# Expert stage: row chunks over three banks, later low parts, tokens as one weight, new quotas; attention fetches spread

**Profile.** How to read it: one execution, slowest core, us unless ns; L and a number is a source line. 1 busy time by engine, 2 the same in 40 slices (tenths; PEclk the granted TensorE clock), 3 DMA queues, 4 the chain that set the end, 5 groups by cost and what they waited for, 6 DMA issues and landing times. The chain is left out here.

```text
span 887.2 us, 16308 instructions
## 1 busy us (share of the span) xinstructions
PE 795.2 (90%) x5900; PEld 720.1 (81%) x5900; DVE 595.1 (67%) x1496; ACT 455.4 (51%) x1057; POOL 211.6 (24%) x258
## 2 busy tenths in 40 slices
PE   6888879999999999999999997268898898979995
PEld 4666669999989989989989986258798897979995
DVE  5987958767768777786786765778677667663121
ACT  5998957556456555555655552031525334343461
POOL 5563002422412431241251210010111111212211
PEclk9998989999999999999999998559899999989998
DMA  6988414467475565565555531286768676786960
GB/s 219 286 294 299 138 63 143 166 216 232 169 237 184 196 221 182 193 204 214 173 199 173 185 140 63 77 309 220 263 230 288 239 272 222 239 289 201 355 238 27
DMA packets 73865, 183.22 MB, mean 207 GB/s; under 512 B 7056, under 2 KB 26000, under 8 KB 73792
## 3 DMA queue, kind: packets, MB, share of 16 engines
q1 hardware_dynamic: 49648, 96.19, 30.8%
q0 software_dynamic: 24000, 85.73, 28.7%
q10 hardware_dynamic: 144, 0.31, 0.1%
HBM read 134.50 MB, written 47.71 MB: 205 GB/s over the span
## 5 line engine op out<-in xcount | busy, mean ns | idle before, releaser
L799 ACT ACTIVATE d_angle<-d_angle 128x384 f32<-128x384 f32 x96 | 50.5, 526 | 154.2 <-DVE d_angle L727 154.2
L663 PE MATMUL d_x<-k_w_hi,d_gh 128*128 128x512 f32 x288 | 113.9, 395 | 0.6 <-DVE d_gl L737 0.6
L665 PE MATMUL d_x<-k_w_lo,d_gh 128*128 128x512 f32 x288 | 113.6, 395 | 0.0
L664 PE MATMUL d_x<-k_w_hi,d_gl 128*128 128x512 f32 x288 | 113.5, 394 | 0.0
L723 DVE TENSOR_SCALAR d_turns<-d_h 128x384 int32<-128x384 f32 x96 | 53.3, 555 | 69.4 <-PE d_h L646 69.2
L599 POOL DMA_DIRECT2D w_low<-k_raw x64 | 36.5, 571 | 262.3 <-DVE k_raw L767 262.3
L737 DVE TENSOR_TENSOR d_gl<-d_angle,d_gh 128x384 fp32r<-128x384 f32 x96 | 68.5, 714 | 31.7 <-ACT d_gh L808 28.3
L646 PE MATMUL d_h<-k_xh,k_w_hi 128*128 128x384 f32 x384 | 83.9, 341 | 1.7 <-PEq L138 1.7
L1426 ACT ACTIVATE k_w_hi<-k_raw 128x1024 fp32r<-128x1024 f32 x64 | 67.3, 1052 | 33.3 <-DMA k_raw<-in_w 33.2
L646 PE MATMUL d_h<-k_xl,k_w_hi 128*128 128x384 f32 x384 | 83.3, 339 | 0.0
L646 PE MATMUL d_h<-k_xh,k_w_lo 128*128 128x384 f32 x384 | 83.3, 339 | 0.0
(11 more groups left out here) (194 smaller groups left out, 1796.2 us busy)
## 6 DMA issues: line engine op xcount, KB each, us to landing
k_raw<-in_w POOLq DMA_DIRECT2D x64, 512.0 KB, 5.0
w_low<-k_raw POOLq DMA_DIRECT2D x64, 512.0 KB, 3.0
k_raw<-in_w SPq DMA_DIRECT2D x64, 512.0 KB, 5.2
k_w_lo<-w_low SPq DMA_DIRECT2D x64, 512.0 KB, 6.4
a_v<-in_vW SPq DMA_DIRECT2D x16, 384.0 KB, 6.8
a_q<-in_qT SPq DMA_DIRECT2D x16, 288.0 KB, 3.5
x<-k_plain SPq DMA_DIRECT2D x16, 288.0 KB, 6.1
x_rows<-d_xs SPq DMA_DIRECT2D x18, 256.0 KB, 2.1
```

Of the source, the lines that this page charges most:

```text
L663: nc.tensor.matmul(ps_x[m][:], gh[f % GR][:, g], wh[1][:, w], start=f == 0, stop=False)
L664: nc.tensor.matmul(ps_x[m][:], gl[f % GR][:, g], wh[1][:, w], start=False, stop=False)
L665: last = nc.tensor.matmul(ps_x[m][:], gh[f % GR][:, g], wl[1][:, w], start=False, stop=f == FC - 1)
L799: nc.scalar.activation(angle[i][:], angle[i][:], ACT.Abs).then_inc(s_abs, 1)
```

**Starting point.**

| | before |
|---|---|
| median time | 885.14 us |
| profiled execution: time, span | 889.32 us, 887.2 us |
| PE, DVE, ACT, POOL busy | 795.2, 595.1, 455.4, 211.6 us |
| 550 to 580 us (routing alone): PE busy, PEclk | 6.95 of 30 us, 0.50 |
| 590 to 800 us (experts beside routing): PE busy, DVE busy, PEclk | 184.32, 142.91 of 210 us, 0.94 |
| 800 to 887 us (last experts): PE busy, PEclk | 78.15 of 87 us, 0.97 |

**Task.**

```python
# attention: B, H, S, D = 4, 8, 576, 64; half of the heads local (32 keys), half strided (every 32nd key)
scores = scale * q @ k.T;  attn = softmax(where(mask, scores, -1e9));  x = (attn @ v)  # -> [2304, 512]
# dense: d_ff = 2048
h = x @ w_in;  x = (h * cos(h)) @ w_out
# experts: N, D, E, F = 2304, 512, 8, 1024, capacity N // E = 288
logits = x @ w_gate
for idx in argsort(-logits.flatten()):            # best pair of token and expert first
    tok, e = idx // E, idx % E
    if assigned[tok] >= 0 or counts[e] >= cap: continue
    assigned[tok] = e; counts[e] += 1
for e in range(E):
    out[mask_e] = relu(x[mask_e] @ w1[e]) @ w2[e]
```

**Patch.** The row chunks of a later expert go to the banks `ps_x`, `ps_h[0]`, `ps_h[1]`, `ps_x`; only the last waits for a low part. `late` shifts VectorE's low parts back by four pieces from phase 2 on, and one call (`AMID`) stands between a phase's members and its remaining updates. `given` is now a table filled before the experts. A token's expert is kept as one number per token (`given`, `wanted`, `wants`) instead of a row of eight flags. Places of the rows in the list and all quotas are new. In attention the last two fetches of GpSimd wait for later pairs.

```diff
@@ -42,6 +42,7 @@
 IN_FLIGHT = 2
+PIECE_PAIRS, TILE_PAIR = (10, 13), 11

@@ -276,12 +277,15 @@
 
                 pool.wait_ge(s_x0[0], n + 2)
                 fetch(n + IN_FLIGHT)
-            for n in range(IN_PIECES + IN_FLIGHT, IN_PIECES + RAWS):
-                fetch(n)
             fill_tables(pool, tables, s_tab)
+            pool.wait_ge(s_x0[0], PIECE_PAIRS[0] + 2)
+            fetch(IN_PIECES + IN_FLIGHT)
+            pool.wait_ge(s_x0[0], TILE_PAIR + 2)
             for i in range(2):
                 pool.wait_ge(s_x0out[i], 8 * PAIRS + DMA_SEED)
             load_tile(pool, 0, 0, s_first)
+            pool.wait_ge(s_x0[0], PIECE_PAIRS[1] + 2)
+            fetch(IN_PIECES + IN_FLIGHT + 1)
             split_tile(pool, 0)
 
         def stream(slot):
...
@@ -888,14 +890,14 @@
         digits = sb("digits", [P, 1], f32)
         digit = sb("digit", [P, 1], f32)
         tied = sb("tied", [P, 1], f32)
-        passed = sb("passed", [P, NB], bf16)
+        cand = sb("cand", [P, NB, E], bf16)
+        wanted = sb("wanted", [P, NB], f32)
+        wants = sb("wants", [P, NB], f32)
         wsel = sb("wsel", [P, 1], f32)
         wstar = sb("wstar", [P, 1], f32)
-        closing = sb("closing", [P, E], f32)
         closed = sb("closed", [P, 1], f32)
         gone = sb("gone", [P, 1], f32)
-        fresh = sb("fresh", [P, NB, E], bf16)
-        prod = mark[:].bitcast(bf16).rearrange("p c e -> p (c e)").rearrange("p (a c e) -> p a c e", a=2, c=NB)
+        fresh = sb("fresh", [P, NB], f32)
         member = sb("member", [P, 2 * NB], bf16)
         running = sb("running", [P, 2 * NB], f32)
         rank = sb("rank", [P, 2 * NB], f32)
...
@@ -983,7 +985,7 @@
 
         def rows_bank(j, c):
 
-            return ps_x if j else ps_y[c]
+            return (ps_x, *ps_h, ps_x)[c] if j else ps_y[c]
 
         def back_bank(j, b):
 
@@ -1065,12 +1067,16 @@
 
             def rows(j, c):
                 if c == 0:
+                    if j:
+                        pe.wait_ge(s_xlo, DC * j)
                     pe.wait_ge(s_ids, E if j == LAST - 1 else j + 1)
                     pe.wait_ge(s_xg, 16 * SBN * (j + 1))
                     if j >= 2:
                         pe.wait_ge(s_ys, SBN * (j - 1))
-                if j:
-                    pe.wait_ge(s_xlo, DC * j + c)
+                if j and c in (1, 2):
+                    pe.wait_ge(s_hlo, F2C * (j - 1) + F2C - 2 + c)
+                if j and c == DC - 1:
+                    pe.wait_ge(s_xlo, DC * j + 1)
                 for b in range(SBN):
                     last = nc.tensor.transpose(rows_bank(j, c)[:, b * SB:(b + 1) * SB], xg[:, b, c * P:(c + 1) * P],
                                                identf[0:SB, 0:SB])
@@ -1293,9 +1299,11 @@
             def phase(k):
                 slot = 0
                 key, spare = keys2
-                step(V.tensor_tensor(cand, choice[:], over(free[:], E), ALU.mult))
+                late = LATE if k > 1 else 0
+                step(V.tensor_tensor(cand[:], choice[:], over(free[:], E), ALU.mult))
                 V.tensor_copy(crowd[:].rearrange("p c (r e) -> p c r e", e=E),
-                              cand.unsqueeze(2).to_broadcast([P, NB, P // E, E]))
+                              cand[:].unsqueeze(2).to_broadcast([P, NB, P // E, E]))
+                V.tensor_tensor(wanted[:], markmax[:], free[:], ALU.mult)
                 for r, n in enumerate(COUNTED):
                     if r == 0 or r == HIGH_ROUNDS:
                         V.tensor_tensor(above[:, :, 0:n], over(key[:], n), across(steps_t[r][:], n), ALU.is_ge)\
@@ -1308,12 +1316,12 @@
                                                ALU.subtract, ALU.is_ge).then_inc(s_above, 1)
                         step(V.tensor_scalar(spare[:], key[:], digit[:], float(QUAD), ALU.subtract, ALU.mult))
                         key, spare = spare, key
-                    low_parts(reach(k, slot))
+                    low_parts(reach(k, slot) - late)
                     slot += 1
                     if r == 0:
                         if k > 1:
                             owners()
-                        low_parts(reach(k, slot))
+                        low_parts(reach(k, slot) - late)
                         slot += 1
                     if r == 1 and k > 1:
                         numbers(k - 1)
@@ -1325,29 +1333,27 @@
                         step(V.scalar_tensor_tensor(spare[:], key[:], digit[:], lowf[:], ALU.subtract, ALU.add))
                         key, spare = spare, key
 
-                step(V.tensor_scalar(passed[:], key[:], digit[:], None, ALU.is_ge),
-                     V.tensor_scalar(wsel[:], digits[:], digit[:], w8col[:], ALU.is_equal, ALU.mult))
+                step(V.tensor_scalar(wsel[:], digits[:], digit[:], w8col[:], ALU.is_equal, ALU.mult),
+                     V.scalar_tensor_tensor(fresh[:], key[:], digit[:], wanted[:], ALU.is_ge, ALU.mult),
+                     V.tensor_scalar(tied[:], digit[:], -1.0, None, ALU.add))
                 step(most(wstar, wsel),
-                     V.tensor_tensor(fresh[:], cand, over(passed[:], E), ALU.mult),
+                     V.tensor_tensor(given[:], given[:], fresh[:], ALU.add),
                      V.scalar_tensor_tensor(reached_f[:, 0:n], upto[:], digit[:], ps_r[:, 0:n], ALU.is_equal, ALU.mult,
                                             accum_out=gone[:]))
                 V.tensor_scalar(expert_no[:, k:k + 1], wstar[0:1, :], -1.0, float(E), ALU.mult, ALU.add)\
                     .then_inc(s_eno, 1)
-                step(V.tensor_scalar(closing[:], w8[:], wstar[:], None, ALU.is_equal),
-                     V.tensor_tensor(given, given, fresh[:], ALU.add),
-                     V.tensor_scalar(tied[:], digit[:], -1.0, None, ALU.add))
-                step(V.tensor_tensor(prod.rearrange("p a b e -> p (a b) e"), takers[:].rearrange("p a b e -> p (a b) e"),
-                                     closing[:].unsqueeze(1).to_broadcast([P, 2 * NB, E]), ALU.mult),
-                     V.scalar_tensor_tensor(free[:], key[:], digit[:], free[:], ALU.is_lt, ALU.mult))
-                step(V.tensor_reduce(member[:], prod.rearrange("p a b e -> p (a b) e"), AX.X, ALU.max),
-                     V.tensor_scalar(shut[:], closing[:], -FAR, None, ALU.mult))
-                V.scalar_tensor_tensor(member[:, NB:2 * NB], key[:], tied[:], member[:, NB:2 * NB], ALU.is_equal, ALU.mult)\
+                step(V.tensor_scalar(wants[:], wanted[:], wstar[:], None, ALU.is_equal),
+                     V.tensor_scalar(member[:, 0:NB], given[:], wstar[:], None, ALU.is_equal))
+                V.scalar_tensor_tensor(member[:, NB:2 * NB], key[:], tied[:], wants[:], ALU.is_equal, ALU.mult)\
                     .then_inc(s_mem, 1)
+                low_parts(min(reach(k, slot) - late, reach(k, slot - 1) + AMID))
+                step(V.tensor_scalar(shut[:], w8[:], wstar[:], -FAR, ALU.is_equal, ALU.mult),
+                     V.scalar_tensor_tensor(free[:], key[:], digit[:], free[:], ALU.is_lt, ALU.mult),
+                     V.tensor_scalar(closed[:], w8col[:], wstar[:], FAR, ALU.is_equal, ALU.mult),
+                     V.scalar_tensor_tensor(open_[:], w8[:], wstar[:], open_[:], ALU.not_equal, ALU.mult))
                 step(V.tensor_tensor(logits[:], logits[:], across(shut[:], E), ALU.add),
-                     V.tensor_scalar(closed[:], w8col[:], wstar[:], FAR, ALU.is_equal, ALU.mult),
-                     V.tensor_tensor(open_[:], open_[:], closing[:], ALU.subtract))
-                step(V.scalar_tensor_tensor(places[:], places[:], gone[:], closed[:], ALU.subtract, ALU.max))
-                low_parts(reach(k, slot))
+                     V.scalar_tensor_tensor(places[:], places[:], gone[:], closed[:], ALU.subtract, ALU.max))
+                low_parts(reach(k, slot) - late)
                 if k == 0:
                     positions(k, True)
                     owners()
@@ -1355,24 +1361,23 @@
                     keys()
                 elif k < LAST - 1:
                     keys()
-                    low_parts(reach(k, slot) + 6)
+                    low_parts(reach(k, slot) + RANKED[0])
                 else:
-                    step(V.tensor_tensor(last_w[:], open_[0:1, :], w8[0:1, :], ALU.mult))
+                    step(V.tensor_tensor(last_w[:], open_[:], w8[:], ALU.mult))
                     step(V.tensor_reduce(last_sum[:], last_w[:], AX.X, ALU.add))
-                    V.tensor_scalar(expert_no[:, LAST:E], last_sum[:], -1.0, float(E), ALU.mult, ALU.add)\
+                    V.tensor_scalar(expert_no[:, LAST:E], last_sum[0:1, :], -1.0, float(E), ALU.mult, ALU.add)\
                         .then_inc(s_eno, 1)
                 if k:
                     positions(k, True)
                     if k < LAST - 1:
-                        low_parts(reach(k, slot) + 12)
+                        low_parts(reach(k, slot) + RANKED[1])
 
             dve.wait_ge(s_tab, N_TABLES)
             keys()
```

(27 more changed lines are left out.)

**Forecast.** TensorE was taken to set the pace where experts overlap with routing, busy 184 of 210 us. Waits, first closings, quotas and attention summed as 885.1 - 13 - 1.5 - 1.5 - 1 = 868 us, range 858 to 879.

**Effect.** New time over old: 0.9627, so faster.

The kernel after takes 854.04 us (median, 852.99 to 857.34) against 886.02 us for the kernel before in the same comparison: a ratio of 0.9627, interval 0.96 to 0.9655, so 32 us faster. 868 us was predicted, with a range from 858 to 879 us: the kernel got faster, as forecast, but by 32 us instead of 17.

What follows compares the result with a forecast made beforehand.

Steps and rivals of the forecast that it cites:

- the discount on the waits: Where experts overlap with routing: of TensorE's 11.0 + 4.9 + 3.2 us of waits, about 13 us come back, the rest stays.
- The first two closings: Closings of the first two routing phases: nothing overlaps with routing there, so the shorter closing counts in full, about 1.5 us.
- the new quotas of the third and last phases: Quotas of the third and last routing phases: the new ones are worth 1 to 2 us by estimate.
- the shorter closing is mostly hidden in later phases: Later routing phases: dropping product and reduction, 0.46 and 0.45 us per closing, about 0.2 us given back, is mostly hidden.
- Attention: at most 1 us: Attention: TensorE waited only 1.5 us in 115 for a late transfer, so spreading the fetches gives at most 1 us.
- The way to a slower kernel: Beside routing: later low parts hold hidden banks, 0.4 us per some 50 groups, 20 us, ending at 888 us; slower 0.06.

**Why the kernel got faster, and why by twice what was predicted.**

**The main cause.** At the end of each of the middle experts TensorE waited: for the gather of the next rows, for the low part of one chunk before it could turn the next one in the same bank, and, longest, 2.6 us in four of five, for the low part of the fourth chunk, which VectorE reached only after the closing of a routing phase. The change removes nearly all of this: the second to sixth expert take 32.0 to 32.8 us each instead of 34.7 to 38.5, together 24.6 of 34.4 us of span, and TensorE is busy for 40.00 of every 40 us from 640 to 760 us. It is the joint work of two parts, banks and order, neither of which does it alone. The three banks alone gave 4 us (882.6 us). The kernel after with the old order kept 14 us of its gain (872.2 us), with one bank none (887.0 us). With both, but the old routing entries, it took 857.9 us, and with everything 854.0 us. The new order brings all four low parts ahead of the closing; the banks let two chunks stand side by side in the list without a wait. In one bank each pair costs a trip over ScalarE and VectorE, 18.5 us of waits in 11 places. The new routing entries were not run by themselves in the kernel before.

**The first step that failed: the discount on the waits.** The prediction found 19.1 us of such waits, took back 13 and left 6 as smaller waits, since the shifted quotas would make TensorE meet routing elsewhere. Of the 19.1 us only 0.7 us for a gather and 1.3 us ahead of the first expert stayed, so the waits gave 17 us, 4 more than forecast. The fear was not baseless: two pieces of quota moved in the kernel before removed the largest wait and made a new one for the members, 5.1 us in six, so only 5 us were won. But the change moved all quotas together, with 18 pieces instead of 13 between the last count and the ranks, and beside the experts that wait came once, 1.4 us.

**The second, and the larger: a term for the clock was missing.** The waits were priced by their own length. In the kernel before the granted clock was 0.94 from 590 to 800 us and fell to half behind long waits; in the kernel after it is 1.00. Of three middle experts with the same waits the one whose wait left the clock alone took 36.9 us, the two others 38.3 and 38.5: about 1.5 us for each fall. The second to sixth expert have four falls, so the clock is about 6 of the 24.6 us. Their waits, those for the hidden layer's low parts included, went from 17.5 to 1.6 us, which makes 15.9; some 2 to 3 us stay unassigned. Another 2 us of clock, by estimate, lie in the first expert (below).

**Mis-sized: what lies ahead of and in the first expert.** The first two closings were to give 1.5 us, as nothing would overlap with routing there, and the new quotas of the third and last phases another 1 to 2. The stretch up to the first hidden matmul got 3.0 us shorter: 0.9 us by the shorter first closing, against 0.7 reckoned, and 2.1 us because the first quotas take the low parts of the first rows one counting round earlier, which the prediction did not read out of them. The second closing does overlap: before, it came at 599.6 us with the first expert's hidden matmuls running since 590.7 us, and TensorE waited 0.4 us for its members. The first expert, beside the second and the third phase, got 5.3 us shorter. Before, TensorE waited there 3.0 us for two masks and then 2.4 us for the gather of the next rows, and the clock was at 0.50 from 622 to 628 us. As TensorE was busy for 3.5 of the last 4 us of it, that half clock cost about 2 us by estimate.

**Right: the shorter closing is mostly hidden in later phases.** With the old entries put back into the kernel after, the third to fifth expert lose 0.2 us each. It holds for the new order alone. In the old order, where the low part stands behind the closing, the second to sixth expert took 184.8 us with three banks and the old entries, and 174.9 us with three banks and the new ones: four waits of 2.6 us became 1.6 us, and three of four falls of the clock went with them.

**Attention: at most 1 us, and none is seen.** The dense stage starts at 119.7, 116.7 and 115.1 us in profiled executions with the old fetches, and at 117.2, 115.1, 115.0, 115.1 and 115.9 us with the new ones. The 1.8 us by which the two first profiles differ at the end of the dense stage lie within this scatter; the spread fetches were not run alone. TensorE's wait for the late transfer was 1.5, 0.7 and 0 us in the three executions with the old fetches, and 0 in the five with the new ones.

**The way to a slower kernel** was low parts four pieces later holding the hidden banks, 0.4 us in each of some 50 groups. It did not come about: the hidden matmuls wait 1.6 us in all for a low part of the hidden layer, against 2.9 us before. These low parts had room, as the bank is used again only two hidden groups later.

**What to carry to other kernels.**

Before a wait is discounted, ask what the change leaves in its place and look for room there: here nearly every wait of the stretch had room once banks and order moved together, and TensorE reached 40.00 of 40 us. A wait that comes back with each round is priced with the clock behind it: compare two rounds with the same waits, one of which kept its clock. Buffers and order are one thing in such a list: undo each by itself before either is called the cause; three banks gave 4 us alone and were worth 33 us in the new order.

**What the runs showed of the hardware that was not expected.**

The same kind of wait did not always lower the clock. In the kernel before, waits of 2.6 us at the ends of experts were followed by a granted clock of 0.50 to 0.62 in three places and by 1.00 in a fourth, and a wait of 2.5 us inside the sixth expert by 0.50. Four waits of 1.6 us, with the fourth chunk put back behind the closing, left it at 1.00 from 590 to 800 us. Two shorter waits close together did come ahead of a fall: in the kernel before, two waits of 1.5 us for masks between 617.8 and 621.5 us, with only 0.6 us of work between them, were followed by a granted clock of 0.50 in 622 to 624 us. The start of the dense stage, in kernels that do the same up to there, lay between 115.1 and 119.7 us in single executions, so a gain of 1 us in attention can't be read from two traces.
